# Attention, experts and gated product on one core: order of the first loads and of the first bias rows, of attention's end and of the gated layers' products

### Which function is being tuned?

```python
# attention: 16 heads (8 pairs), S = 576, D = 64, float32
cum = np.cumsum(np.maximum(s, 0), axis=-1)
scores = scale * q @ k.T + np.minimum(-(cum[:, None] - cum[None, :]), 0)   # causal mask first
attn = np.exp(scores - scores.max(-1)); attn /= attn.sum(-1) + 1e-9
x = attn @ v                                  # 1152 x 512
# experts, weighed by P (softmax and 8 rounds of row and column scaling)
for e in range(8):
    out += P[:, e:e+1] * (np.maximum(x @ w1[e], 0) @ w2[e])
# gated layers
out2 = ((out @ w_a) * (out @ w_b)) @ w_out
```

### What was edited?

In period 0 the second half of the first pair's bias rows is spread right behind the first half, in place of two filler products. SyncE loads the bias tails of pair 0, the rows and tails of pair 1 and most of the queries and keys of pair 2 before the values of pair 0; the last rows of queries and keys of pair 2 follow the values. The loading of the first expert weights comes after the values of its period, and GpSimd's preparation of them one period later. GpSimd masks the next pair's rows ahead of the low parts of x. In the gated layers the sum that becomes the first product (c00) has a second buffer for every other set, and both products of a set are split into high and low parts in the next set. At attention's end a few copies change places, and the addition of the small constant takes it from a column of a tile.

```diff
@@ buffers
+    kept["c00_odd"], at = sb("kept_c00_odd", [PART, LONG], F32, wg_at)
+    def c00_of(i):
+        return "c00_odd" if isinstance(i, int) and i > 8 * E and i % 2 == 1 else "c00"
@@ SyncE (load_nat is split into load_main and load_last)
         sp.dma_start(cum_ap, cum_rows[0:HEADS, :]).then_inc(cum_stored, DMA)
-        sp.wait_ge(zero_set, 2)
-        load_v(0)
         sp.wait_ge(cum_stored, DMA)
         load_tails(0)
         load_rows(1)
+        sp.wait_ge(tr_mm, 1)
+        load_main(0, qf, 2, q_loaded)
+        load_tails(1)
+        sp.wait_ge(tr_mm, 2)
+        load_main(1, kf, 2, k_loaded)
+        sp.wait_ge(zero_set, 2)
+        load_v(0)
+        sp.wait_ge(tr_mm, 3)
+        load_last(0, qf, 2, q_loaded)
+        load_last(1, kf, 2, k_loaded)
         for p in range(PAIRS):
-            if p + 2 < PAIRS:
+            if 0 < p < PAIRS - 2:
                 load_qk(p + 2)
-            if p == 0:
-                load_tails(1)
-            if p == 1:
-                load_unit(0, 0, w1f[0, :, :, 0, 0, :], w1f[0, :, :, 1, 0, :])
...
             if p + 1 < PAIRS:
                 load_v(p + 1)
+            if p == 1:
+                load_unit(0, 0, w1f[0, :, :, 0, 0, :], w1f[0, :, :, 1, 0, :])
@@ GpSimd, period k
             wide_reciprocals(k - 1)
+            if k == 3:
+                mix(0, 0, 1)
+            if k == 4:
+                high_first(0)
+            if k in (5, 6):
+                low_first(0, k - 5)
+            mask_first(k + 1)
             low_x(k - 2, 0)
             low_x(k - 2, 1)
-            mask_first(k + 1)
-            if k == 2:
-                mix(0, 0, 1)
-            if k == 3:
-                high_first(0)
-            if k in (4, 5):
-                low_first(0, k - 4)
@@ ScalarE, attention's end
         high_hidden(0, 0, 0, 0, 0, 0)
+        keep_one(1, 1, 1, True)
         high_t(2, 0)
-        high_t(3, 0)
-        keep_one(1, 1, 1, True)
         copy_pT(last, 6)
         copy_pT(last, 0)
+        high_t(3, 0)
         copy_spread(last, 0)
@@ ScalarE, gated layers
                 if n > 0:
+                    high_ab(j - 1, n - 1, *sets[n - 1], 0)
                     high_ab(j - 1, n - 1, *sets[n - 1], 1)
...
-                high_ab(j, n, m, s, 0)
+            high_ab(len(sets) * (g + 1) - 1, len(sets) - 1, *sets[-1], 0)
@@ VectorE, add_eps
-            dve.tensor_scalar(sums_eps[:, z, :], sums[:, z, :], EPS, None, ALU.add).then_inc(eps_done, 1)
+            dve.tensor_tensor(sums_eps[:, z, :], sums[:, z, :], small[:, 70:71].broadcast_to([PART, 9]),
+                              ALU.add).then_inc(eps_done, 1)
@@ VectorE, before_c00
-                at_least(dve, ab_lo, 2 * (i - 8 * E) - 1)
+                at_least(dve, ab_lo, 2 * (i - 8 * E) - 3)
@@ VectorE, attention's end: copy_pT(last - 1, 4) behind invert in the last period; then
         copy_pT(last, 4)
+        copy_pT(last, 3)
         sum_t(4, 0)
-        copy_pT(last, 3)
@@ VectorE, gated layers
                 if n > 0:
+                    low_ab(j - 1, n - 1, *sets[n - 1], 0)
                     low_ab(j - 1, n - 1, *sets[n - 1], 1)
...
-                low_ab(j, n, m, s, 0)
+            low_ab(len(sets) * (g + 1) - 1, len(sets) - 1, *sets[-1], 0)
@@ TensorE, periods -1 and 0
             score(k, 0)
             score_masks(k, 0)
-            if k == 0:
-                spread_first_bias(1)
             score(k, 1)
...
                 if k == -1:
                     spread_first_bias(0)
-                    for i in range(2):
-                        keep_going()
+                    spread_first_bias(1)
```

More of the change, by code:

```diff
@@ L131, in attention_experts_product @@
     wgf, _ = sb("wgf", [PART, KC, E], F32)
+    wg_at = place["at"]
     wg, _ = sb("wg", [PART, KC, PART], F32R)
+    kept["c00_odd"], at = sb("kept_c00_odd", [PART, LONG], F32, wg_at)
+    assert at <= place["at"]
     P, _ = sb("P", [PART, NT, E], F32)
@@ L335, in attention_experts_product @@
     x2_tlo = sem("x2_tlo")
+    eps_set = sem("eps_set")
     ab_mixed_lo = sem("ab_mixed_lo")
@@ L562, in _, with load_main @@
         cum_ap = cum_dram.ap()
-        def load_nat(i, src, p, loaded):
+        def load_main(i, src, p, loaded):
             z = p % 2
@@ L568, in load_nat, with load_last @@
                              src[2 * p + r, 0:MAIN, :].rearrange("(t p) d -> p t d", p=PART)).then_inc(loaded[z], DMA)
+        def load_last(i, src, p, loaded):
+            z = p % 2
             sp.dma_start(nat[z][0:TAIL, i, FULL, :, :],
@@ L574, in load_qk @@
                 sp.wait_ge(tr_mm, 3 * (p - 2) + 3)
-            load_nat(0, qf, p, q_loaded)
-            load_nat(1, kf, p, k_loaded)
+            load_main(0, qf, p, q_loaded)
+            load_last(0, qf, p, q_loaded)
+            load_main(1, kf, p, k_loaded)
+            load_last(1, kf, p, k_loaded)
         def load_bias(p):
@@ L693, in _ @@
         pool.memset(small[:, 64:65], 1.0).then_inc(one_set, 1)
+        pool.memset(small[:, 70:71], EPS).then_inc(eps_set, 1)
         pool.memset(wg[:, :, :].bitcast(F32), 0.0).then_inc(zero_set, 1)
@@ L887, in multiply @@
             pool.wait_ge(c10_done if b == 0 else c01_done, i + 1)
-            one, two = (kept["c00"], kept["c10"]) if b == 0 else (kept[f"c01_{n % 2}"], kept["c11"])
+            one, two = (kept[c00_of(i)], kept["c10"]) if b == 0 else (kept[f"c01_{n % 2}"], kept["c11"])
             pool.tensor_tensor(one[:, 0:width(s)], one[:, 0:width(s)], two[:, 0:width(s)], ALU.mult).then_inc(ab_done, 1)
@@ L1205, in high_ab @@
             act.wait_ge(ab_done, 2 * j + b + 1)
-            src = kept["c00" if b == 0 else f"c01_{n % 2}"]
+            src = kept[c00_of(8 * E + j) if b == 0 else f"c01_{n % 2}"]
             copy(hh[:, m, columns(b, s)], src[:, 0:width(s)], ab_hi)
@@ L1333, in add_eps @@
             z = p % 2
+            dve.wait_ge(eps_set, 1)
             dve.wait_ge(exp_done, 9 * p + 9)
-            dve.tensor_scalar(sums_eps[:, z, :], sums[:, z, :], EPS, None, ALU.add).then_inc(eps_done, 1)
+            dve.tensor_tensor(sums_eps[:, z, :], sums[:, z, :], small[:, 70:71].broadcast_to([PART, 9]),
+                              ALU.add).then_inc(eps_done, 1)
         def invert(p):
@@ L1401, in add_c00 @@
                 before_c00(i)
-            add(kept["c00"], i, nth, 2, s, kept[f"one_{nth % 2}"], c00_done, first)
+            add(kept[c00_of(i)], i, nth, 2, s, kept[f"one_{nth % 2}"], c00_done, first)
         def before_c00(i):
             if isinstance(i, int) and i >= 8 * E:
-                at_least(dve, ab_lo, 2 * (i - 8 * E) - 1)
+                at_least(dve, ab_lo, 2 * (i - 8 * E) - 3)
                 return
@@ L1473, in _ @@
                 biased(k, 2, 0)
-                copy_pT(k - 1, 4)
                 if k < PAIRS - 1:
+                    copy_pT(k - 1, 4)
                     copy_pT(k - 1, 3)
@@ L1478, in _ @@
                 invert(k - 1)
+                if k == PAIRS - 1:
+                    copy_pT(k - 1, 4)
                 biased(k, 2, 1)
```

### What did one profiled run look like?

One profiled execution on the slowest core, in us unless ns is written; L12 is line 12 of the kernel. 1 busy time (PEld: TensorE's weight loads), 2 busy tenths in 40 slices (PEclk: granted clock), 3 DMA queues, 4 the chain that ended last, 5 costly groups with the idle time before them and its releaser, 6 DMA issues. The chain is left out here.

```text
span 1069.5 us, 19211 instructions
## 1 busy us (share of the span) xinstructions
PE 1064.8 (100%) x6687; PEld 965.0 (90%) x6687; DVE 715.8 (67%) x1503; ACT 423.8 (40%) x984; POOL 367.0 (34%) x493
## 2 busy tenths in 40 slices
PE   9999999999999999999999999999999999999999
PEld 7878989989898998989899898989989899898997
DVE  7889876657465665746566564656656688596692
ACT  6998535324151432415143241514324434132220
POOL 3786612214041321404132140413214285154430
PEclk9999999999999999999999999999999999999999
DMA  8782220211111021111102111111211002102002
GB/s 187 189 188 65 60 59 27 55 55 44 40 39 58 20 58 51 47 39 39 50 28 59 48 50 39 39 43 36 59 46 55 23 18 80 40 21 80 21 1 88
DMA packets 93429, 60.04 MB, mean 56 GB/s; under 512 B 32928, under 2 KB 79776, under 8 KB 93376
## 3 DMA queue, kind: packets, MB, share of 16 engines
q1 hardware_dynamic: 92144, 59.02, 19.9%
q10 hardware_dynamic: 1232, 0.33, 0.2%
HBM read 56.94 MB, written 2.40 MB: 55 GB/s over the span
## 5 line engine op out<-in xcount | busy, mean ns | idle before, releaser
L812 POOL TENSOR_TENSOR hl<-kept_c,hh 128x320 fp32r<-128x320 f32 (+1 forms) x128 | 105.5, 824 | 523.6 <-ACT kept_c L1014 523.6
L2105 PE MATMUL bank<-w2h,hh 128*128 128x512 f32 x680 | 266.4, 392 | 0.0
L2106 PE MATMUL bank<-w2l,hh 128*128 128x512 f32 x680 | 264.9, 390 | 0.0
L2107 PE MATMUL bank<-w2h,hl 128*128 128x512 f32 x680 | 264.9, 390 | 0.0
L1583 DVE SCALAR_TENSOR_TENSOR acc<-bank,P,acc 128x512 f32<-128x512 f32 x135 | 101.3, 751 | 196.0 <-PE bank L2107 196.0
L1395 DVE TENSOR_TENSOR kept_c<-bank,kept_c 128x256 f32<-128x256 f32 (+1 forms) x440 | 184.4, 453 | 38.8 <-PE bank L1963 35.0
L1961 PE MATMUL bank<-xh,w1h 128*128 128x320 f32 (+1 forms) x704 | 209.5, 298 | 0.3
L1963 PE MATMUL bank<-xh,w1l 128*128 128x320 f32 (+1 forms) x704 | 208.5, 296 | 0.0
L1962 PE MATMUL bank<-xl,w1h 128*128 128x320 f32 (+1 forms) x704 | 208.5, 296 | 0.0
L1012 ACT ACTIVATE hh<-kept_c 128x256 fp32r<-128x256 f32 (+1 forms) x256 | 113.3, 443 | 156.3 <-DVE kept_c L1395 156.3
L912 ACT ACTIVATE kept_one<-bank 128x256 f32<-128x256 f32 (+1 forms) x88 | 34.8, 395 | 322.7 <-PE bank L1963 322.6
(11 more groups left out here) (163 smaller groups left out, 1434.0 us busy)
## 6 DMA issues: line engine op xcount, KB each, us to landing
raw<-in_moe_w SPq DMA_DIRECT2D x32, 512.0 KB, 3.6
raw<-in_moe_w SPq DMA_DIRECT2D x32, 256.0 KB, 2.7
raw<-in_moe_w SPq DMA_DIRECT2D x64, 128.0 KB, 2.7
bias<-cum_dram SPq DMA_DIRECT2D x14, 256.0 KB, 3.5
raw<-in_moe_w_a SPq DMA_DIRECT2D x12, 256.0 KB, 2.9
raw<-in_moe_w_b SPq DMA_DIRECT2D x24, 128.0 KB, 2.9
raw<-in_moe_w_out SPq DMA_DIRECT2D x6, 512.0 KB, 3.7
bias_tail<-cum_dram SPq DMA_DIRECT2D x16, 144.0 KB, 4.3
```

The lines of the kernel that those rows point to most:

```text
L812: pool.tensor_tensor(hl[:, 3 - place, columns(b, s)], src[:, 0:width(s)], hh[:, place, columns(b, s)].bitcast(F32), ALU.subtract).then_inc ...
L2105: pe.matmul(bank, hh[:, place, at], w2h[:, place, :], start=(nth == 0), stop=False)
L2106: pe.matmul(bank, hh[:, place, at], w2l[:, place, :], start=False, stop=False)
L2107: ins = pe.matmul(bank, hl[:, 3 - place, at], w2h[:, place, :], start=False, stop=(nth == 3))
```

### How long did it take before?

| what | value |
|---|---|
| median of 3 runs | 1071.4 us |
| the profiled execution's own time | 1071.67 us |
| its span in the trace | 1069.5 us |
| TensorE busy | 1064.8 us (100%) |
| VectorE busy | 715.8 us (67%) |
| ScalarE busy | 423.8 us (40%) |
| GpSimd busy | 367.0 us (34%) |
| granted TensorE clock, mean | 1.0 of full speed |

### What was predicted before the run?

TensorE was taken to bound the kernel from about 155 us on, ScalarE attention's steady periods. Period 0, loads, attention's end and gated layers sum as 0.25 + 0.9 + 0.3 + 0.3, about 1.8 us off 1071.4: 1069.6 us, range 1067.2 to 1072.0.

### Did it help?

About level: a run takes 0.19% more time than it did.

The changed kernel takes 1073.58 us (median of 11 runs, 1072.72 to 1075.44) against 1072.0 us (1071.33 to 1072.32) for the kernel before, run beside it: a ratio of 1.0019, 95% interval 1.0011 to 1.0027 (the ratios are worked out from all runs; the two medians alone give 1.0015). It is slower by about 1.6 us, outside the predicted range, and its runs scatter by 2.7 us where those of before scatter by 1.0 us. The profiled execution took 1073.57 us, with a span of 1071.6 us; the granted clock is 1.0 in both.

A forecast was written before the change was run, and what follows sets the result against it.

The forecast's parts named there:

- The largest term: Loads in attention: second tails ahead of the values, pair 2's bias rows issued 1 to 1.5 us earlier; counted as 0.9 us.
- ScalarE's chain: Attention, its steady periods bound by ScalarE (9.53 of 10 us): 0.5 to 1.2 us of the earlier loads should reach it.
- The way to the other side: Values and later tails land in full DMA stretch, 25 to 30 us; products or scores wait about 3 us, ending at 1073.0 us.
- the slower outcome: Whole kernel: the changed kernel slower than the one before; chance 0.10.
- the 0.2% that had the largest chance: Whole kernel: time within 0.2% of the kernel before; chance 0.46, against 0.44 for faster by over 0.2%.
- The masking moved ahead: GpSimd in attention's later periods: masking ahead of the low parts helps as much as the earlier bias rows.
- Period 0: Bias spread's second half (1.08 us) replaces two filler products; second scores about 0.3 us earlier, VectorE's chain gains 0.2 to 0.3 us.
- Attention's end: Reordering where VectorE is the full engine; may give 0.3 us.
- The gated layers: Second buffer and later split of the first product remove waits of VectorE and ScalarE alone; three groups together 0 to 0.7 us.

### Why was the prediction wrong?

**The main cause.** The change forecast as 1.8 us faster is 1.6 us slower because two new waits, 1.74 and 1.42 us in the profiled execution, outweigh 1.2 us of gains (0.48 in the first period, 0.21 at attention's end, 0.52 in the gated layers). With the first wait taken away alone the ratio to the kernel before falls from 1.0019 to 1.0005 (1072.2 us), with the second alone to 1.0004 (1071.75 us), with both to 0.9995 (1071.11 us, interval 0.9986 to 1.0004, clear of the changed kernel's 1.0011 to 1.0027).

- *The first wait, for 32 KB of queries.* TensorE may transpose pair 2's queries only when all three of their loads have landed. The change issues the third, their last 64 rows, behind pair 1's tails, pair 2's keys and pair 0's values; it lands at 20.59 us instead of 16.51 us, and TensorE, which is ready at about 19 us, waits 1.66 us. With the last rows directly behind the main rows and all else as changed they land at 16.53 us, TensorE doesn't wait, and the engines, which the change leaves 1.26 us behind at 27 us, are 0.50 us ahead there. With the last rows ahead of the values but still behind tails and keys 0.45 and 0.91 us of wait stayed; with the values issued in SyncE's idle gap, while it waits for the store of the sums, 1.04 and 2.00 us. So it is the place in the stream of loads, and neither the values alone nor the gap.
- *The second wait, a collision of VectorE with GpSimd.* The change moves GpSimd's preparation of the first weights one period later: its last 2.81 us start at 75.56 us, where they had ended at 71.09 us. So in the last period GpSimd starts the next unit's sums at 83.63 us instead of 80.71 us, beside VectorE's addition of the small constant, and that takes 1.71 us instead of 0.16 us. (That the preparation makes GpSimd late is read from the two traces; no run put it back.) With GpSimd's two sums put behind the widening of the reciprocals it took 0.36 us and the loss from 78 to 84 us fell from 1.42 to 0.07 us. VectorE's own new order, with a copy behind the reciprocal, is the smaller part by the traces: with the copy put back the addition still took 1.00 us and 0.85 us were lost (1072.06 us, ratio 1.0007). The new form of the addition isn't the cause: beside another GpSimd instruction at 90.74 us the old form had taken 1.40 us, and the new one takes 1.38 us there. In time, moving the sums was worth 1.1 to 1.3 us in three pairs of kernels (1072.36 to 1071.06, 1072.5 to 1071.32, 1072.2 to 1071.11 us) and 1.8 us in the changed kernel itself (1073.58 to 1071.75 us, of which 0.3 us is the difference of the kernel before between the two series). The Trainium skill, "SBUF — State Buffer", section "Who interferes with whom", says that a VectorE instruction with two inputs in SBUF contends with a GpSimd instruction that reads SBUF; the trace agrees, with 0.16 us against 1.71 us. The section also says, of VectorE's 2-port modes, that whichever issues first holds the shared ports for its whole instruction and the other blocks. By recorded starts the trace doesn't show such an order: the addition lasted through three GpSimd instructions in a row that start 10, 276 and 959 ns behind it (an earlier one was still running for another 46 ns).

**The steps of the prediction.**

- The largest term, 0.9 us for the loads: with the second tails ahead of the values, the bias rows of pair 2 were to be issued 1 to 1.5 us earlier. Wrong, and with the wrong sign. They go out at 19.66 us instead of 17.45 us. The tails leave their place in front of them, but the values and the last rows enter it, and SyncE's wait for the store of the sums, which the values had filled, becomes an idle gap (the store is issued by 7.07 us, the next load at 8.78 us). I counted what the change took away ahead of these rows, and not what it put there.
- Of this, 0.5 to 1.2 us were to reach ScalarE's chain. There was nothing to reach it. GpSimd's longest wait for these rows grew to 4.07 us, and that did not matter either: with the last rows behind the main rows the bias rows were still issued at 18.82 us, and the engines stayed 0.4 to 0.6 us ahead until 78 us.
- The way to the other side was named as loads landing late in a full DMA stretch, about 3 us, ending at 1073.0 us (with the forecast's own gains its sum would be 1069.6 + 3 = 1072.6 us). That is the first wait in kind, with 1.74 us; I gave the slower outcome one chance in ten, and looked at the values and tails, not at the rows of the next pair that had been put behind them. The measured ratio, 1.0019, falls within the 0.2% that had the largest chance, 0.46, but by gains and losses that the forecast did not have: that is luck.
- The masking moved ahead was counted as help, and the weight preparation moved one period later was put at nothing, without a reason; together with VectorE's new order it brought the 1.42 us of the collision. That GpSimd's work falls on other instructions of VectorE when it is moved was not considered, though the kernel before had the same collision once already (1.40 us for the same addition at 90.7 us).
- Period 0, the second half of the bias spread moved ahead, forecast at 0.2 to 0.3 us: right in mechanism, 0.48 us in the profiled execution (0.21 to 0.9 us in others). Attention's end, 0.3 us: 0.21 us, and nothing in the four kernels with GpSimd's sums moved, so this gain hangs on where the sums stand. The gated layers, 0 to 0.7 us: 0.52 us, of which the first group gains 0.79 and later groups give back 0.27.

With the first wait and the collision both taken away the kernel takes 1071.11 us against 1071.7 us for the kernel before, ratio 0.9995 with an interval of 0.9986 to 1.0004: the rest of the change is worth perhaps half a microsecond, which these runs don't separate from nothing. The two losses vary from run to run (the first was 0.87 to 1.74 us in three executions with the same loads), which fits the wider scatter; that it makes all of the scatter was not shown. Two of the changed kernel's slowest runs, 1075.44 and 1074.96 us, had a mean granted TensorE clock of 0.998 instead of 1.0; without them the median is 1073.57 us, hardly another.

### What carries over to other kernels?

When loads are reordered, look for the last load that each consumer's wait counts, however small: 32 KB behind some larger loads held up a whole pair of heads, and issuing it 3 us earlier, but still behind the same neighbours, did not help. For every load that leaves a place in a queue, write down what moves into it and what waits it had been hiding. And when work of GpSimd is moved in time, check which VectorE instructions it will run beside; an addition of nine elements per partition took ten times its length there (1.71 us against 0.16 us).

### What did the runs show of the hardware?

- A load issued later can land earlier. With the values in the gap the last query rows (32 KB) were issued at 14.63 us and landed at 20.74 us, 5.5 us after the end of the issue, while bias rows (256 KB) issued at 15.98 us landed at 20.23 us. In the same execution the queue took 1.9 us for the values (128 KB) issued at 7.13 us, with a DMA share of 0.86 from 5 to 10 us against 1.05 from 14 to 21 us. The Trainium skill, "DMA: Bandwidth & Descriptors", section "Queues, rings and completion order", says that completion isn't first in, first out per issuing engine; the trace agrees.
- A VectorE instruction that is held up beside GpSimd counts as busy. The addition's 1.71 us show as its duration, not as idle time with a releaser, so no view of waits names it; it shows only against the other times of the same instruction (0.16 us in the first six periods of the changed kernel).
- Whether the collision happens can change from run to run: in two executions with the same programs of GpSimd and VectorE the sums began 276 and 264 ns after the addition, and it took 1.71 us in the one and 0.33 us in the other. Whether these 12 ns decide it was not shown.
- Five runs had a mean granted TensorE clock of 0.998: two of the changed kernel, two of the one with GpSimd's sums moved (1073.89 and 1073.85 us) and one of the one with VectorE's copy put back (1074.35 us). They took 1.4 to 2.3 us more than the medians of their kernels. All three kernels issue the last query rows behind the values; the 66 runs of the six other variants had 1.0. No trace of the five was kept, so when the clock fell, and whether TensorE's wait for the rows had to do with it, isn't shown.
